# Linear-attention stage: 64-key score blocks, an unscaled carried state between the backward scans, 64-row output tiles

**Trace summary.** How to read it: one execution, slowest core, us unless ns; L and a number is a source line. 1 busy time by engine, 2 the same in 40 slices (tenths; PEclk the granted TensorE clock), 3 DMA queues, 4 the chain that set the end, 5 groups by cost and what they waited for, 6 DMA issues and landing times.

```text
span 883.7 us, 16276 instructions
## 1 busy us (share of the span) xinstructions
PE 829.5 (94%) x5962; PEld 774.4 (88%) x5962; DVE 465.5 (53%) x1028; ACT 309.5 (35%) x682; POOL 125.1 (14%) x121
## 2 busy tenths in 40 slices
PE   5888878867999999999999999999999999999998
PEld 4787777766988899999888999988899999889998
DVE  4999998999345653222455322245642223565221
ACT  4454453543034541122444222244532124454111
POOL 4545554553000000000000000000000000000000
PEclk8788898999599999999999999999999999999999
DMA  6654746563310000002000000200000000000000
GB/s 156 180 112 97 199 110 166 121 135 55 100 55 1 1 1 19 10 10 75 1 1 1 10 10 19 75 1 1 1 1 19 19 19 1 1 1 2 19 19 19
DMA packets 102199, 40.69 MB, mean 46 GB/s; under 512 B 86000, under 2 KB 101488, under 8 KB 102128
## 3 DMA queue, kind: packets, MB, share of 16 engines
q1 hardware_dynamic: 101856, 38.55, 17.4%
q0 software_dynamic: 272, 1.18, 0.4%
HBM read 30.19 MB, written 9.54 MB: 45 GB/s over the span
## 4 chain that ended last, share of the span: by engine, by line
PE 77%; DVE 17%; issue 3%; SPq 1%; DMA 0%; DVEq 0%; ACT 0%; ACTq 0%
PE sc_ps L1327 27%; PE tp L1445 17%; PE mx_ps L1367 8%; PE tp L1355 4%; DVE state L943 4%; PE sc_ps L1462 4%; DVE suf L881 3%; DVE grow L897 3%; PE tp L1327 3%; PE mx_ps L1327 3%; PE mx_ps L1462 2%; PE sc_ps L1344 2%; PE y_ps L1286 2%; DVE at L921 1%; DVE state L934 1%
## 5 line engine op out<-in xcount | busy, mean ns | idle before, releaser
L856 ACT ACTIVATE hT_hi<-sc_ps 128x256 fp32r<-128x256 f32 x144 | 55.4, 385 | 203.0 <-PE sc_ps L1327 203.0
L1327 PE MATMUL sc_ps<-aT_hi,w_hi 128*128 128x256 f32 x432 | 123.5, 286 | 0.0
L1327 PE MATMUL sc_ps<-aT_hi,w_lo 128*128 128x256 f32 x432 | 122.3, 283 | 0.0
L1327 PE MATMUL sc_ps<-aT_lo,w_hi 128*128 128x256 f32 x432 | 122.2, 283 | 0.0
L1013 DVE TENSOR_REDUCE nmax<-sc_ps 128x1 f32<-128x768 f32 (+2 forms) x96 | 59.8, 623 | 87.8 <-PE sc_ps L1344 86.4
L1184 DVE SCALAR_TENSOR_TENSOR hT_lo<-sc_ps,hT_hi 128x256 fp32r<-128x256 f32 x144 | 60.7, 424 | 72.8 <-ACT hT_hi L856 72.1
L1445 PE MATMUL tp<-w_hi,hT_hi 128*128 128x384 f32 x288 | 97.3, 338 | 0.0
L1445 PE MATMUL tp<-w_hi,hT_lo 128*128 128x384 f32 x288 | 96.8, 336 | 0.0
L1445 PE MATMUL tp<-w_lo,hT_hi 128*128 128x384 f32 x288 | 96.8, 336 | 0.0
L687 POOL TENSOR_TENSOR rstd<-vare,power 128x1 f32<-128x1 f32 x24 | 13.2, 548 | 568.7 <-DVE vare L1061 568.7
L1367 PE MATMUL mx_ps<-v_sb,pT 128*128 128x64 f32 x672 | 82.5, 274 | 0.0
(11 more groups left out here) (164 smaller groups left out, 1684.4 us busy)
## 6 DMA issues: line engine op xcount, KB each, us to landing
nat_w<-in_w SPq DMA_DIRECT2D x16, 288.0 KB, 3.4
nat_k<-in_k SPq DMA_DIRECT2D x16, 288.0 KB, 4.0
nat_r<-in_r SPq DMA_DIRECT2D x16, 288.0 KB, 3.8
vc<-in_v SPq DMA_DIRECT2D x32, 144.0 KB, 2.8
stage<-in_moe_w_ch SPq DMA_DIRECT2D x6, 768.0 KB, 6.0
x_scratch<-ystage SPq DMA_DIRECT2D x16, 288.0 KB, 3.0
out<-ost SPq DMA_DIRECT2D x24, 192.0 KB, 1.9
xs<-x_scratch SPq DMA_DIRECT2D x3, 1152.0 KB, 6.5
```

The lines of the kernel that those rows point to most:

```text
L856: nc.scalar.activation(hT_hi[:, n % FT, :], sc_ps[:, n % 4 // 2, n % 2, 0:TF], ACT.Relu).then_inc(h_hi, 1)
L1327: last = pe.matmul(o, a, c, start=(i == 0), stop=(i == len(ops) - 1), skip_group_check=True)
```

**Old kernel.**

| | us |
|---|---|
| median of 3 runs | 884.02 (882.79 to 885.76) |
| profiled execution, its own time | 885.2 |
| profiled execution, span in the trace | 883.7 |
| mean granted TensorE clock | 0.961 of 2.4 GHz |
| turns 1 to 14 of stage one, first mask to first mask (13 turns) | 31.53 to 208.16 |

**Computes.**

```
for t in range(S):
    cur = einsum('bhd,bhe->bhde', u * k[t], v[t])
    y[t] = einsum('bhd,bhde->bhe', r[t], state + cur)
    state = w[t][..., None] * state + einsum('bhd,bhe->bhde', k[t], v[t])
```

**Change tried.**

- The score product of a chunk is cut into 64-key blocks: keys 0 to 63 against all 128 queries, keys 64 to 127 against queries 64 to 127 only. The quarter (late keys, early queries) is not computed; it stands in `at` as zeros written once at the start. Each matmul has 64 columns of weights and writes 64 partitions (all but the first of a call).
- VectorE's mask covers the right half of the columns only (384 elements in place of 768). ScalarE copies the upper left blocks (`early`, twice a turn) as soon as VectorE has masked; GpSimd then cuts their triangles in place (`triangles`, once a unit).
- The state is carried unscaled: `carry[c+1] = carry[c] * whole[c] + kv[c]`, read from `kv_ps`, one step after each of the six backward scans; ScalarE makes `state[c] = carry[c] * whole[c]` (5 small copies a unit). `decays` moves to the head of VectorE's turn, `growth` ahead of the first `y_half`.
- `key_values` and `outputs` work in 64-column tiles; `vc` and `y_ps` are unpadded (48 per head).

Cut to its core (the body of the old VectorE `states` goes; it stands above):

```diff
-        upper = sb("upper", [P, P])
+        later = sb("later", [P, HALF])
...
-        vc = sb("vc", [P, 2, NC, 2, HALF], on=p1)
+        vc = sb("vc", [P, 2, NC, 2, D], on=p1)
...
-        at = sb("at", [P, 2, G, 2, GC, C], on=p1)
-        state = sb("state", [P, NC, 2, HALF], on=p1)
+        at = sb("at", [P, 2, 2, NC, C], on=p1)
+        carry = sb("carry", [P, NC, PW], on=p1)
+        state = sb("state", [P, NC, PW], on=p1)
...
             for e in range(1, E):
                 pool.memset(before[:, e, 0:e], 1.0)
             pool.memset(power[:, :], -0.5)
-            pool.memset(state[:, :, :, :], 0.0)
-            pool.memset(vc[:, :, :, :, D:HALF], 0.0)
             pool.memset(suf[:, :], 1.0).then_inc(const_ok, 1)
-            for pad in (pad_r, pad_k, pad_w):
-                pool.memset(pad[:, :, :, D:HALF], 1.0).then_inc(const_ok, 1)
+            for pad, fill in ((pad_w, 1.0), (pad_k, 0.0), (pad_r, 0.0)):
+                pool.memset(pad[:, :, :, D:HALF], fill).then_inc(const_ok, 1)
...
+                pool.wait_ge(early_ok, un * G + G)
...
+            def triangles(un, i):
+
+                x = at[0:HALF, i % 2, :, :, 0:HALF].rearrange("p h c t -> p (h c) t")
+                pool.affine_select(out=x, in_=x, compare_op=ALU.is_gt, fill=0.0, base=0,
+                                   pattern=[[0, 2 * NC], [1, HALF]], channel_multiplier=-1).then_inc(tri_ok, 1)
...
             def turn(un, b, i):
                 if i >= 1:
                     diagonal(un - 1, b, i - 1)
+                    triangles(un - 1, i - 1)
...
+            def early(un, i, g):
+
+                act.wait_ge(at_ok, un * G + g + 1)
+                if i >= 2:
+                    act.wait_ge(y_full, (un - 1) * G)
+                nc.scalar.activation(at[0:HALF, i % 2, :, g * GC:(g + 1) * GC, 0:HALF],
+                                     a_ps[0:HALF, :, 0:GC * C].rearrange("p h (c t) -> p h c t", t=C)[:, :, :, 0:HALF],
+                                     ACT.Copy).then_inc(early_ok, 1)
+
+            def states(un, i):
+
+                for c in range(1, NC):
+                    act.wait_ge(carry_ok, un * (NC - 1) + c)
+                    nc.scalar.activation(state[:, c, :], carry[:, c, :], ACT.Copy,
+                                         scale=whole[:, i % HP, c:c + 1]).then_inc(state_ok, 1)
...
                 act.wait_ge(kv_full, un)
                 nc.scalar.activation(khn[:, :, :].rearrange("p c d -> p (c d)"), tp1[:, 0:S],
                                      ACT.Copy).then_inc(khn_ok, 1)
+                if i >= 1:
+                    states(un - 1, i - 1)
                 if i == 0:
                     unit_squares(0)
+                early(un, i, 0)
                 if exists(un + 2):
                     padded(b, 0, i + 2)
                 if exists(un + 1):
                     keys_out(un + 1)
+                    early(un, i, 1)
...
+            states(NU - 1, HP - 1)
+            early(NU - 1, HP - 1, 1)
...
+                    if c == NC - 1:
+                        done.then_inc(suf_ok, 1)
+                    between(c)
...
-                dve.tensor_tensor(at[:, i % 2, g, :, :, :],
-                                  a_ps[:, :, 0:GC * C].rearrange("p h (c t) -> p h c t", t=C),
-                                  upper[:, :].unsqueeze(1).unsqueeze(1).to_broadcast([P, 2, GC, C]),
+                dve.tensor_tensor(at[:, i % 2, :, g * GC:(g + 1) * GC, HALF:C],
+                                  a_ps[:, :, 0:GC * C].rearrange("p h (c t) -> p h c t", t=C)[:, :, :, HALF:C],
+                                  later[:, :].unsqueeze(1).unsqueeze(1).to_broadcast([P, 2, GC, HALF]),
                                   ALU.mult).then_inc(at_ok, 1)
...
+            def carried(un, i, c):
+
+
+                if c == 0:
+                    dve.wait_ge(kv_full, un + 1)
+                    dve.tensor_copy(carry[:, 1, :], kv_ps[:, 0:PW]).then_inc(carry_ok, 1)
+                elif c < NC - 1:
+                    dve.wait_ge(carry_ok, un * (NC - 1) + c)
+                    dve.scalar_tensor_tensor(out=carry[:, c + 1, :], in0=carry[:, c, :],
+                                             scalar=whole[:, i % HP, c:c + 1], in1=kv_ps[:, c * PW:(c + 1) * PW],
+                                             op0=ALU.mult, op1=ALU.add).then_inc(carry_ok, 1)
...
+            dve.memset(kv_ps[:, :], 0.0).then_inc(zeros_ok, 1)
+            dve.memset(at[HALF:P, :, :, :, 0:HALF], 0.0).then_inc(zeros_ok, 1)
...
-                if i >= 1:
-                    states(un - 1, i - 1)
+                if i == 0:
+                    decays(1, 1)
+                elif exists(un + 1):
+                    decays(un + 1, i + 1, lambda c: carried(un - 1, i - 1, c))
+                else:
+                    for c in range(NC):
+                        carried(un - 1, i - 1, c)
                 if isinstance(un, int) and un == NU - 1:
                     dve.wait_ge(rows_full, 1)
                     dve.tensor_copy(rows_ok[:, :], tp1[0:1, 0:1]).then_inc(rows_read, 1)
                 masked(un, i, 0)
                 if exists(un + 1):
-                    decays(un + 1, i + 1)
+                    growth(un + 1, i + 1)
...
-                    growth(un + 1, i + 1)
...
-            states(NU - 1, HP - 1)
             masked(NU - 1, HP - 1, 1)
+            for c in range(NC):
+                carried(NU - 1, HP - 1, c)
...
+                    pe.wait_ge(early_ok, un * G + g)
                 for c in range(g * GC, (g + 1) * GC):
-                    for hh in range(2):
-                        rows = slice(hh * HALF, hh * HALF + D)
-                        cs = slice(c * C, (c + 1) * C)
-                        o = (c - g * GC) * C
-                        last = pe.matmul(a_ps[:, hh, o:o + C], khat[rows, i % 2, cs], qhat[rows, i % HP, cs],
-                                         start=True, stop=True)
+                    o = (c - g * GC) * C
+                    for half in range(2):
+                        keys = slice(c * C + half * HALF, c * C + half * HALF + HALF)
+                        after = slice(c * C + half * HALF, c * C + C)
+                        for hh in range(2):
+                            rows = slice(hh * HALF, hh * HALF + D)
+                            if half == hh == o == 0:
+                                last = pe.matmul(a_ps[:, 0, 0:C], khat[rows, i % 2, c * C:c * C + C],
+                                                 qhat[rows, i % HP, c * C:c * C + C], start=True, stop=True)
+                                continue
+                            last = pe.matmul(a_ps[half * HALF:half * HALF + HALF, hh, o + half * HALF:o + C],
+                                             khat[rows, i % 2, keys], qhat[rows, i % HP, after], start=True, stop=True)
...
-                    last = pe.matmul(kv_ps[:, c * PW:(c + 1) * PW], khn[:, c, :], vc[:, i % 2, c, :, 0:D],
-                                     start=(c == 0), stop=True, skip_group_check=True)
+                    for hh in range(2):
+                        last = pe.matmul(kv_ps[hh * HALF:hh * HALF + HALF, c * PW + hh * D:c * PW + hh * D + D],
+                                         khn[:, c, hh * HALF:hh * HALF + HALF], vc[:, i % 2, c, hh, :],
+                                         start=True, stop=True)
...
+                pe.wait_ge(tri_ok, un + 1)
+                pe.wait_ge(state_ok, un * (NC - 1) + (g + 1) * GC - 1)
                 pe.wait_ge(y_out, un * G + g)
                 for j in range(GC):
                     c = g * GC + j
-                    yc = y_ps[:, j * P:(j + 1) * P]
-                    first = j == 0
-                    if c:
-                        pe.matmul(yc, qhat[:, i % HP, c * C:(c + 1) * C], state[:, c, :, :], start=first, stop=False,
-                                  skip_group_check=True)
+                    for half in range(2):
+                        ts = slice(half * HALF, half * HALF + HALF)
+                        if c:
+                            pe.matmul(y_ps[ts, j * PW:(j + 1) * PW],
+                                      qhat[:, i % HP, c * C + half * HALF:c * C + half * HALF + HALF], state[:, c, :],
+                                      start=j == 0, stop=False, skip_group_check=True)
                     for hh in range(2):
-                        last = pe.matmul(yc[:, hh * HALF:(hh + 1) * HALF], at[:, i % 2, g, hh, j, :], vc[:, i % 2, c, hh, :],
-                                         start=first and c == 0 and hh == 0, stop=True, skip_group_check=True)
+                        for half in range(2):
+                            ts = slice(half * HALF, half * HALF + HALF)
+                            last = pe.matmul(y_ps[ts, j * PW + hh * D:j * PW + hh * D + D], at[:, i % 2, hh, c, ts],
+                                             vc[:, i % 2, c, hh, :], start=j == 0 and c == 0 and hh == 0, stop=True,
+                                             skip_group_check=True)
```

(36 more changed lines are left out.)

18 lines of the change are left out of this document (7 added, 11 removed).

**After the run.** Faster: a run takes 2.8% less time than it did.

The changed kernel takes 858.84 us (median, 857.12 to 860.97) against 884.87 us (882.79 to 885.76): ratio 0.9716, 95% interval 0.969 to 0.9741. The forecast was 864 us in 853 to 894. The profiled execution took 859.27 us, with a span of 857.8 us. Its page: busy line, granted clock by slice, and the engines' shares of the chain that ended last.

What follows compares the result with a forecast made beforehand. VectorE's own instructions were taken to set stage one's 13.59 us turns. Turns save 26 us and the end 2 to 3, together 28; 8 is set against that for the clock: 885.2 - 20 = 865, median 864 us, range 853 to 894.

Steps and rivals of the forecast that it cites:

- The bound: Stage one, turns 1 to 14: VectorE's own instructions set the turn, busy 96%, 13.59 us from first mask to first mask.
- VectorE's terms: VectorE's turn: old states 3.77 us and masks 0.8 go, carries add 1.4; alone it needs 10.4 us with `low`, 9.2 without.
- The collision: State steps on VectorE, disturbed by GpSimd: taken as gone with one PSUM operand; otherwise each unit would pay 1.4 us more.
- The loop through ScalarE: Stage-one turns: second mask, `early`, copies and squares ahead of the next first scan; 12.15 us with `low`, about 11.0 without.
- The loop through TensorE: Stage-one turns: first `y_half`, outputs, `key_values`, next first carry; 9.7 us with tiles side by side, 11.2 one after the other.
- The largest unknown: Cost of one narrow TensorE matmul: taken as 0.055 us, 0.08 for state products; bounds half of this and 0.11.
- by instruction count: Rival, chance 0.16: TensorE's 136 narrow instructions a turn each cost nearly a full one; 903 us at 0.075 us each.
- by sequence: Rival, chance 0.18: TensorE's column tiles follow one another; turns of 12.15 and 11.4 us, 874 us in all.
- The clock: Half-clock stretches in the turns: 8 us set aside, 0.6 per turn, because TensorE's narrow instructions stand in the loop.
- in the turns they cost nothing: GpSimd's triangles, 1.1 us a unit: hidden in the turns while TensorE transposes and scores; without that cover up to 1 us.
- The end: End of stage one: serial chain 4.6 us longer before the last outputs, TensorE's part shorter; 2 to 3 us less.
- The change leaves them alone: Stages two and three, from 250 us on: TensorE's, busy 629.67 of 633.70 us, and untouched by the change.

Runs made afterwards that it cites:

- kernel 4: Changed kernel, but the carry steps add a constant SBUF tile in place of the key-value products in PSUM (output wrong): 894.0 us, ratio 1.0113.
- kernel 7: Changed kernel with weight copies ahead of the second early copy, the new order at the end, and the wait for the squares split: 834.3 us, ratio 0.9437.
- kernel 3: Changed kernel with ScalarE's two weight copies moved ahead of its second early copy: 845.6 us, ratio 0.9567.
- kernel 10: kernel 3 plus the split wait (first backward scan no longer waits for the second squares), without the new order at the end: 838.6 us, ratio 0.9483.
- kernel 1: Changed kernel with the output products back at 128 columns of weights; tiles of scores and `key_values` stay: 902.6 us, ratio 1.0216.
- kernel 5: Changed kernel without the 64-key score blocks and with output products at 128 columns of weights: 869.1 us, ratio 0.9875.
- kernel 11: Kernel before the change, with only its output products cut into two 64-column tiles: 873.8 us, ratio 0.9869.
- kernel 6: Changed kernel; in the last unit `early` is copied ahead of the states, and from turn 13 `diagonal` no longer waits for that copy: 853.6 us, ratio 0.968.
- kernel 2: Changed kernel without the 64-key score blocks, early copies and triangles; carry, moved scans and output tiles stay: 832.7 us, ratio 0.9417.
- kernel 9: kernel 7 plus 64 long-satisfied waits on TensorE ahead of the last unit's outputs: 830.9 us, ratio 0.9382.
- kernel 8: Changed kernel plus 64 long-satisfied waits on TensorE ahead of the last unit's outputs: 854.0 us, ratio 0.9671.

**Why the prediction was right, point by point.**

**The bound, and VectorE's terms.** Right. The turns fell by what the old states, the masks and the new carries account for, down to where other engines wait. Carries: their durations are 0.23 + 4 x 0.29 = 1.39 us, but each overlaps the scan behind it. Counted as the prediction counts, from start to start, they take 0.15 + 4 x 0.21 = 1.0 us of its 1.4. The collision is gone, and kernel 4 shows what it would have cost: the prediction's 1.4 us per unit was half of the 2.9 measured. VectorE's own 10.4 and 9.2 us are not reached here; kernel 7 comes near with 10.13 on average.

**The loop through ScalarE.** Right, shown by kernels 3 and 10. Turns with weight splitting last 11.99 us on average (12.15 forecast), those without 10.61 to 11.62 (11.0 forecast). At full clock they are 11.7 and 10.6: each sum had 0.4 us too much. Over half of that lies in the scans with their carries, 3.07 us from the first scan to `whole` in place of 3.3. One term was misread: `growth` with its reciprocal takes 2.48 us in the kernel before (184.84 to 187.32) and not 2.55. Four of the thirteen turns, 7, 9, 11 and 13, do not end in a wait for the squares: in them TensorE is the bound at the lower clock (busy 11.41 of 11.62 us in turn 9).

**The loop through TensorE.** The largest unknown fell on the forecast's side: a chunk takes 0.41 us where I had 0.37 side by side and 0.75 in sequence, and `key_values` 0.79 where I had 0.5. The rivals by instruction count and by sequence are out. By the Trainium skill (page "TensorE: Matmul & The Clock Gate", Part 3: loads overlap only where the row group differs) the second would have held. The same part also gives a measured speedup of 2.38 for three column tiles, so the page as a whole does not speak for the sequence. Here the tiles share their rows, and 0.41 us a chunk leaves no room for the sequence: the measurement decides for column tiles. What I had not seen is how much the change leans on this. I counted the tiles as a risk; kernels 1 and 5 show them as a condition (44 and 36 us).

**The clock.** Eight us were set aside for it. If the thirteen turns ran at 11.74 and 10.6 us, they would take 9 x 11.74 + 4 x 10.6 = 148.1 us; they took 152.6. So 4 to 5 us, and they stand in the six turns with the lower clock. The prediction's reason, narrow instructions in the loop, is not what these rows show: the lower clock begins each time right behind a wait of TensorE for GpSimd.

**GpSimd.** The step "in the turns they cost nothing" failed. The triangles cost 0.89 us (1.1 forecast), but they stand behind `w_lo`, which waits for ScalarE, and TensorE's outputs waited 12.2 us for them in six places. Each of these waits is followed by the lower clock, so the clock's 4 to 5 us may well be the price of this step; no run changed it alone.

**The end.** Forecast about 3 us less after a chain 4.6 us longer. Measured 5.7 less, turn 14 included, for which the prediction's own terms give 4.5: 2.6 for turn 14 (13.59 - 11.0) less 0.6 for the clock, and 2.5 for the end. Both parts are seen by themselves: tiles alone take off 7.0 (kernel 11), and 3.1 of the chain were ScalarE's and GpSimd's order (kernel 6).

**The sum.** 20 us forecast, 26 measured. Term by term against the span: turns and clock -15.9 forecast (176.6 to 153.3, and 13 x 0.57 for the clock), -24.1 measured; turn 14 and the end -4.5, -5.7; start 0, +1.1; stage two 0, +2.8. "The change leaves them alone" was the step that failed for stage two: its code was the same, but lay elsewhere. The gain beyond the forecast is in the turns, 5 us from the sums that were 0.4 too high and 3 from the clock. So the time came within about 5 us of the forecast partly by luck: the turns were taken 8 us too dear, and the 3 us of loss in stage two made up for some of it.

**What the parts are worth.** The tiles alone give 11 us (kernel 11), the carry, the moved scans and the tiled `key_values` without them 15 (kernel 5), the two together 52 (kernel 2): each removes the bound that would stop the other. Adding the blocks costs 26 in the order given, and nothing in the mended one. Nor do they bring anything: kernels 9 and 2 lie 1.8 us apart, of which 0.9 us is the wait at the loop's return. They save VectorE 0.8 us a turn, but TensorE's call gets longer. In the changed kernel, then in kernel 2:

```profile
198.65 0.48 PE L1293 MATMUL a_ps<-qhat,khat 48*128 48x128 f32 x2
199.06 0.86 PE L1296 MATMUL a_ps<-qhat,khat 48*64 48x128 f32 x22
```

```profile
102.55 0.94 PE L1282 MATMUL a_ps<-qhat,khat 48*128 48x128 f32 x12
```

24 blocks end after 1.27 us, 12 full products after 0.94.

**What stays open.** In the changed kernel the lower clock follows TensorE's waits for the triangles, but a wait alone does not decide it: at 65.96 TensorE had stood 1.75 us for a state copy and the clock stayed; in kernel 8 one of five waits of 2 us for the triangles (up to 100.95) was not followed by the lower clock; and kernel 11 has a wait of 1.3 us or more in nearly every turn and few dips. No run was made that changes only these waits. Why the start is 1.1 us later was not tried.

**What to carry to other kernels.**

Where an instruction of an in-order queue is given an input that comes late in the turn, list all that stands behind it in that queue, and who waits for each: moving two copies ahead of it and splitting one wait were worth 20 us of these 859. Try the parts of a change singly and in pairs: here two parts gave together twice the sum of what they gave apart, and a third took half of it back. When a stage that nobody touched gets slower, look at the idle time without a releaser at its loops.

**What the runs showed of the hardware.**

- Two 64-column tiles of the array run side by side: a chunk of 2 + 4 full-width matmuls took 0.67 to 0.69 us before (171.50 to 172.19 to 172.86 in turn 11) and 0.67 in kernel 1, whose other sizes are those of the changed kernel (42.75 to 43.42), the same work in 4 + 8 tiles 0.41 us at full clock and 0.77 at the lower one (205.20 to 205.97 in the last unit).
- TensorE can be busy without a gap for 18.4 us and still be granted the lower clock throughout (kernel 1). I had expected the higher clock from an engine that never pauses. In the changed kernel the lower clock began in the turns only within 2 us after an idle wait of 1.9 to 2.1 us, six times of six.
- A VectorE step with two SBUF operands waits for the end of GpSimd's work, through two instructions in a row if they follow closely, so that it lasts up to 2.3 us (kernel 4); with one operand in PSUM it never did, in 64 steps.
- The return of a hardware loop costs TensorE between 0.7 and 4.9 us over a stage, by where the code lies: 64 more instructions ahead of it took 3 to 4 us off in two kernels. The Trainium skill (page "Runtime: NRT & Kernel Launch", Instruction fetch mechanics) says that a taken branch to a target outside the loaded pages forces a fetch. The rows agree in that the wait stands at the return and changes with the code's place; which pages were loaded no run here shows.
